# Attention, a softplus network and four experts on one core: attention steps placed by a table of slots, the first pair's network pass in fp32, a second set of buffers for the second pair

### Which function is being tuned?

```python
def _attn_ref(q, k, v, a_re, a_im):              # (2, 8, 768, 48) each
    mag = np.sqrt(a_re * a_re + a_im * a_im)
    scale = np.minimum(mag, 0.999) / (mag + 1e-06)
    a_re_n, a_im_n = (a_re * scale, a_im * scale)
    for t in range(S):
        ar, ai = (a_re_n[:, :, t, :, None], a_im_n[:, :, t, :, None])
        new_re = ar * S_re - ai * S_im
        new_im = ar * S_im + ai * S_re
        kv = np.einsum('bhd,bhe->bhde', k[:, :, t], v[:, :, t])
        S_re, S_im = (new_re + kv, new_im)
        y[:, :, t] = np.einsum('bhd,bhde->bhe', q[:, :, t], S_re)
    return y

def _moe_ref(x, w_in, w_out):                    # (1536, 384), (384, 2048), (2048, 384)
    h = x @ w_in
    g = np.maximum(h, 0.0) + np.log1p(np.exp(-np.abs(h)))
    return g @ w_out

def _moe2_ref(x, domain_probs, w1, w2):          # 4 experts, 384 -> 1024 -> 384
    p = domain_probs / (domain_probs.sum(-1, keepdims=True) + 1e-09)
    for e in range(E):
        out += p[:, e:e + 1] * (np.maximum(x @ w1[e], 0.0) @ w2[e])
    return out
```

### What was edited?

Every step of attention gets a name and a slot of its own from a table, which may differ by pair and by chunk. Pair 0 starts 56 slots ahead of its network tiles, pair 1 starts 72 ahead of its own, pair 2 starts 52 ahead, the others 36. Pair 1 works in buffers of its own. The softplus tiles of pair 0 use the weights as loaded, x and the activations in fp32: one product in place of three. Low halves of the weights lie in the memory of the raw weights and are made after the outputs of pair 0 that read them, high halves partly so. At the end of a pair the network's result is copied out of PSUM as it is, by ScalarE (two thirds) and VectorE (one third), and split later; the attention steps of that slot go ahead of the next pair's first outputs.

```diff
-LEAD = 30
-SPAN = 29
+LEADS = (56, 72, 52, 36, 36, 36)
...
-HI_STAGE = (3, 3, 6, 8, 10, 11, 12, 15, 15, 19, 20, 22, 23, 24, 25, 26)
-LO_STAGE = (6, 6, 9, 11, 11, 13, 18, 19, 20, 22, 23, 24, 26, 27, 28, 29)
...
+STAGES = dict(
+    sq=2, m2=3, lnm2=3, rmag=3, mag0=4, magerr=4, lneps=5, mag=6, halfmin=6, absre=6, logr=6, den=6, row_l=7, lnden=6,
+    rden0=7, denerr=7, rden=8, sum_l=(7, 7), tan=8, neg=10, e_l=(7, 8), end_l=(8, 9), trig=10, atan=10, signed=11,
+    theta=12, row_p=12, k_e=10, q_e=15, sum_p=(13, 14), frac=(13, 16), sin=16, q=(17, 20), k=(17, 19), turn=(19, 26),
+    score=(20, 27), second=(21, 29), inter=((21,) * 2 + (22,) * 6, (30,) * 4 + (31,) * 4), intra=((22,) * 1 + (23,) *
+    5 + (24,) * 2, (31,) * 1 + (32,) * 1 + (33,) * 6), ys=(24, 33), kv=(25, 34), x=(25, 34), log=10)
...
+STAGES_OF = {
+    0: dict(
+        sq=(0, 2), m2=(1, 3), lnm2=(0, 4), rmag=(2, 5), lneps=(3, 7), mag0=(5, 8), magerr=(6, 12), halfmin=(1, 8),
+        logr=(5, 12), mag=(6, 13), absre=(8, 11), den=(11, 15), lnden=(13, 16), rden0=(15, 17), denerr=(16, 16),
+        rden=(18, 20), tan=(20, 20), neg=(12, 18), sum_l=(1, 13), e_l=(14, 17), end_l=(19, 22), trig=19, log=31,
+        atan=(21, 22), signed=(21, 25), theta=(21, 25), k_e=(17, 26), q_e=(24, 25), sum_p=(21, 22), frac=(25, 25),
+        sin=(23, 25), q=(25, 27), k=(26, 27), turn=(31, 34), score=(31, 35), second=(34, 36), intra=((35,) * 8, (37,)
+        * 8), ys=(35, 39), x=(36, 41), kv=(41, 41)),
+    1: dict(
+        sq=3, m2=5, lnm2=5, rmag=6, mag0=10, magerr=15, lneps=8, mag=15, halfmin=8, absre=15, logr=21, den=15,
+        row_l=27, lnden=17, rden0=17, denerr=19, rden=21, sum_l=(36, 40), tan=25, neg=23, e_l=(39, 40), end_l=(43,
+        45), trig=-1, atan=25, log=-1, signed=29, theta=35, row_p=38, k_e=50, q_e=39, sum_p=(42, 48), frac=(46, 46),
+        sin=51, q=(50, 54), k=(50, 56), turn=(56, 62), score=(58, 63), second=(59, 65), inter=((59,) * 8, (66,) * 5 +
+        (68,) * 3), intra=((59,) * 3 + (60,) * 5, (68,) * 8), ys=(60, 68), kv=(62, 69), x=(62, 69)),
...
+HI_SLOT = (-46, -35, -34, -29, -25, -18, -10, -8, -6, 14, 15, 15, 21, 23, 24, 28)
+LO_SLOT = (3, 6, 6, 7, 9, 9, 9, 12, 14, 16, 17, 20, 25, 25, 28, 29)
...
+def at(p, s, name, c=None):
+    stage = STAGES_OF.get(p, STAGES)[name]
+    return s == (stage if c is None else stage[c])
...
+        second = [spare_h[:, i * B * DM:(i + 1) * B * DM].rearrange("p (b d) -> p b d", b=B) for i in range(6)] + [
+            xl_raw[:, i, PT:PT + B * DM].rearrange("p (b d) -> p b d", b=B) for i in range(KC)]
...
-            return [(p, g - (SF * p - LEAD)) for p in range(PAIRS) if 0 <= g - (SF * p - LEAD) < SPAN]
+            stages = [(p, g - SF * p + LEADS[p]) for p in range(PAIRS)]
+            return [(p, s) for p, s in stages if 0 <= s < LEADS[p] + LAG]
...
+                if s == 1 and p == 1:
+                    load(w_ar, ar, 1, "ld_ar")
+                    load(w_ai, ai, 1, "ld_ai")
...
+                if s == 8 and p == 1:
+                    load(w_k, kn, 1, "ld_k")
+                    load(w_q, qn, 1, "ld_q")
...
+                w0, w1, w2, w3, w_g, _, w_ar, w_ai, _ = work(p)
+                for cs, n in steps(p, s, "sq"):
+                    landed(act, "ld_ar", p, cs)
+                    wait(act, "sin", before(p))
+                    wait(act, "absf", before2(p))
+                    if p > 1:
+                        act.wait_ge(done["end_p"], 16 * (p if p > 2 else 1))
+                    act.activation(w0[:, cs, :], w_ar[:, cs, :], ACT.Square).then_inc(done["re2"], 1)
+                    landed(act, "ld_ai", p, cs)
+                    wait(act, "cos", before(p))
+                    act.activation(w1[:, cs, :], w_ai[:, cs, :], ACT.Square).then_inc(done["im2"], 1)
...
+                        if p == 1:
+                            wait(act, "k_im", 4)
+                            wait(act, "q_im", 4)
+                            act.wait_ge(done["end_p"], 32)
+                        if p:
+                            act.copy(xh[:, :, tok(p, c)], rows(bank_of(p, 10 + u)[:, 0:DM])).then_inc(done["xh"], 1)
+                        else:
...
-                    act.copy(xh[:, :, p * PT:(p + 1) * PT], rows(o_s[:, 0:KC * PT])).then_inc(x2_hi, 1)
+                    act.copy(xl_raw[:, 0:2, p * PT:(p + 1) * PT], o_s[:, 0:2 * PT].rearrange("p (k t) -> p k t", k=2)
+                             ).then_inc(x2_raw, 1)
...
                     act.activation(geh[:, g % NG, :], h_bank[g % NH][:], ACT.Relu).then_inc(g_hi, 1)
+                if g > SF and g % SF == LAG + 3 and g <= S_TILES + LAG + 3:
+                    p = g // SF - 1
+                    act.wait_ge(x2_raw, 2 * p + 2)
+                    act.copy(xh[:, :, p * PT:(p + 1) * PT], xl_raw[:, :, p * PT:(p + 1) * PT]).then_inc(x2_hi, 1)
...
             def lo_piece(j):
                 dve.wait_ge(w_hi, j + 1)
+                dve.wait_ge(o_done, j + 1)
                 dve.tensor_tensor(wl[:, j % RING, :], w_raw[:, j % RING, :], wh[:, j % RING, :].bitcast(F32),
                                   ALU.subtract).then_inc(w_lo, 1)
...
-                dve.scalar_tensor_tensor(sp[:, g % NH, :], h_bank[g % NH][:, 0:PT], 0.0, sp[:, g % NH, :], ALU.max,
-                                         ALU.add).then_inc(h_read, 1)
+                dst = sp[:, g % NH, :]
+                if g < SF:
+                    dst = g_raw[:, g % NG, :]
+                    if g >= NG:
+                        dve.wait_ge(o_done, g - NG + 1)
+                dve.scalar_tensor_tensor(dst, h_bank[g % NH][:, 0:PT], 0.0, sp[:, g % NH, :], ALU.max, ALU.add
+                                         ).then_inc(h_read, 1)
 
             def shares():
...
+                if g > SF and g % SF == LAG and g <= S_TILES + LAG:
+                    p = g // SF - 1
+                    dve.wait_ge(o_done, (p + 1) * SF)
+                    dve.tensor_copy(xl_raw[:, 2, p * PT:(p + 1) * PT], o_s[:, 2 * PT:3 * PT]).then_inc(x2_raw, 1)
...
-                if g > SF and g % SF == LAG and g <= S_TILES + LAG:
+                for p, s in stages_at(g):
+                    attention(p, s)
+                if g > SF and g % SF == LAG + 8 and g <= S_TILES + LAG + 8:
                     p = g // SF - 1
                     dve.wait_ge(x2_hi, p + 1)
                     cols = slice(p * PT, (p + 1) * PT)
-                    dve.tensor_tensor(xl[:, :, cols], rows(o_s[:, 0:KC * PT]), xh[:, :, cols].bitcast(F32),
+                    dve.tensor_tensor(xl[:, :, cols], xl_raw[:, :, cols], xh[:, :, cols].bitcast(F32),
                                       ALU.subtract).then_inc(x2_lo, 1)
...
-                if s == 6:
-                    for c in range(B):
-                        if p:
+                w0, _, _, w3 = work(p)[:4]
+                for c in range(B):
+                    if at(p, s, "sum_l", c):
+                        if p > 1:
                             wait(pe, "row_l", p)
-                            wait(pe, "ys" if c else "am1", 2 * p - 1)
+                            wait(pe, "am1" if c else "am0", 2 * p - 1)
+                        elif p:
+                            wait(pe, "row_l", p)
+                            wait(pe, "kt0" if c else "xl", 1)
                         else:
                             wait(pe, "logr", c + 1)
-                        pe.matmul(bank_of(p - 1, 9 + c)[:, 0:DM], tri, t3[:, c, :], start=True, stop=True
+                        pe.matmul(bank_of(p - 1, 7 + c)[:, 0:DM], tri, w3[:, c, :], start=True, stop=True
                                   ).then_inc(done["sum_l"], 1)
...
                         wait(pe, "xl", 2 * p + 2)
-                        if p == 0:
-                            wait(pe, "state", 2)
                     if p == 0:
+                        pe.wait_ge(loaded_w[j], 32)
+                    elif p == 1:
                         pe.wait_ge(w_lo, j + 1)
...
                 for k in range(KC):
+                    if g < SF:
+                        mm = pe.matmul(dst, first_of(w_raw, j)[:, k, :], xl_raw[:, k, cols], start=k == 0,
+                                       stop=k == KC - 1)
+                        continue
                     pe.matmul(dst, w_l[:, k, :], xh[:, k, cols], start=k == 0, stop=False)
                     pe.matmul(dst, w_h[:, k, :], xl[:, k, cols], start=False, stop=False)
                     mm = pe.matmul(dst, w_h[:, k, :], xh[:, k, cols], start=False, stop=k == KC - 1)
...
                     if f == 0 and p:
-                        pe.wait_ge(x2_lo, p)
+                        pe.wait_ge(x2_raw, 2 * p)
+                    elif f == 0:
+                        wait(pe, "state", 2)
...
+                if g < SF:
+                    pe.wait_ge(h_read, g + 1)
+                    for i in range(KC):
+                        mm = pe.matmul(dst[i], second_of(w_raw, j)[:, i * P:(i + 1) * P], g_raw[:, g % NG, :],
```

(134 more changed lines are left out.)

466 lines of the change are left out of this document (224 added, 242 removed).

### What does the profiler show before the change?

The page is one execution under the profiler, slowest core; times in us unless marked ns, Lnnn a source line. Parts: engine busy times, 40 slices in busy tenths (PEclk is TensorE's granted clock), DMA queues, the critical chain, the costliest instruction groups (busy, mean ns, idle before and its releaser), DMA issues.

```text
span 850.0 us, 11104 instructions
## 1 busy us (share of the span) xinstructions
PE 765.1 (90%) x4436; PEld 670.0 (79%) x4436; DVE 378.8 (45%) x698; ACT 348.2 (41%) x646; POOL 87.1 (10%) x44
## 2 busy tenths in 40 slices
PE   1575989789799799799999999999999999999996
PEld 0464989789788798799998787787887877877874
DVE  5778656567657567644763212212222122122122
ACT  7665675666665855654752311131112311111110
POOL 0000000000000000000332400043012511010110
PEclk9996988999899998999999999999999999999998
DMA  9401101101101100000314102300032000000111
GB/s 315 155 1 56 39 20 38 38 5 53 38 1 57 38 1 20 1 1 1 122 30 145 43 1 69 105 1 13 0 97 77 1 12 13 1 13 0 50 38 40
DMA packets 41488, 37.15 MB, mean 44 GB/s; under 512 B 2808, under 2 KB 39896, under 8 KB 41432
## 3 DMA queue, kind: packets, MB, share of 16 engines
q1 hardware_dynamic: 41432, 36.39, 13.6%
HBM read 33.98 MB, written 2.38 MB: 43 GB/s over the span
## 4 chain that ended last, share of the span: by engine, by line
PE 68%; DVE 13%; ACT 11%; issue 6%; SPq 1%; DMA 1%; ACTq 0%; DVEq 0%
PE h_bank L1044 9%; PE h_bank L1046 9%; PE h_bank L1045 9%; PE x_bank L1078 7%; PE x_bank L1072 7%; PE x_bank L1069 7%; PE o_s L1069 3%; PE o_s L1072 3%; PE o_s L1078 3%; PE x_bank L949 2%; PE x_bank L1009 2%; PE x_bank L1003 2%; DVE yo L871 2%; DVE sp L840 2%; DVE t L699 2%
## 5 line engine op out<-in xcount | busy, mean ns | idle before, releaser
L1044 PE MATMUL h_bank<-xh,wl 128*128 128x256 f32 (+1 forms) x576 | 204.0, 354 | 7.3 <-DVE sp L845 7.2
L893 DVE SCALAR_TENSOR_TENSOR gel<-h_bank,geh 128x512 fp32r<-128x512 f32 x96 | 66.4, 692 | 307.5 <-ACT geh L687 307.5
L1046 PE MATMUL h_bank<-xh,wh 128*128 128x256 f32 (+1 forms) x576 | 196.7, 341 | 0.0
L1045 PE MATMUL h_bank<-xl,wh 128*128 128x256 f32 (+1 forms) x576 | 196.5, 341 | 0.0
L687 ACT ACTIVATE geh<-h_bank 128x512 fp32r<-128x512 f32 x96 | 57.4, 598 | 315.6 <-PE x_bank L1078 308.8
L1044 PEld LDWEIGHTS h_bank<-xh,wl 128*128 128x128 f32 x576 | 112.2, 195 | 21.5 <-DVE sp L845 7.3
L1045 PEld LDWEIGHTS h_bank<-xl,wh 128*128 128x128 f32 x576 | 112.2, 195 | 12.5 <-issue 0.3
L1046 PEld LDWEIGHTS h_bank<-xh,wh 128*128 128x128 f32 x576 | 112.0, 194 | 11.3
L546 POOL TENSOR_TENSOR wl<-w_raw,wh 128x768 fp32r<-128x768 f32 x32 | 58.9, 1843 | 576.7 <-ACT wh L662 576.7
L1069 PE MATMUL x_bank<-geh,wl 128*128 128x512 f32 x276 | 84.4, 401 | 2.8
L678 ACT ACTIVATE sp<-sp 128x256 f32<-128x256 f32 x96 | 40.0, 417 | 114.0 <-DVE sp L840 113.5
(11 more groups left out here) (112 smaller groups left out, 950.8 us busy)
## 6 DMA issues: line engine op xcount, KB each, us to landing
w_raw<-weights SPq DMA_DIRECT2D x96, 192.0 KB, 3.4
share<-shares SPq DMA_DIRECT2D x12, 256.0 KB, 3.2
b_ai<-im_rows SPq DMA_DIRECT2D x5, 384.0 KB, 3.4
b_ar<-re_rows SPq DMA_DIRECT2D x5, 384.0 KB, 3.7
b_k<-k_rows SPq DMA_DIRECT2D x5, 384.0 KB, 3.3
b_q<-q_rows SPq DMA_DIRECT2D x5, 384.0 KB, 3.9
b_v<-v_rows SPq DMA_DIRECT2D x5, 384.0 KB, 3.2
out_t<-acc SPq DMA_DIRECT2D x8, 192.0 KB, 2.4
```

Source lines behind the costliest of these rows:

```text
L893: dve.scalar_tensor_tensor(gel[:, g % NG, :], h_bank[g % NH][:], 0.0, geh[:, g % NG, :].bitcast(F32), ALU.max, ALU.subtract).then_inc(ge_l ...
L1044: pe.matmul(dst, w_l[:, k, :], xh[:, k, cols], start=k == 0, stop=False)
L1045: pe.matmul(dst, w_h[:, k, :], xl[:, k, cols], start=False, stop=False)
L1046: mm = pe.matmul(dst, w_h[:, k, :], xh[:, k, cols], start=False, stop=k == KC - 1)
```

### What were the times without the change?

| | |
|---|---|
| time, median of 3 runs | 849.63 us (848.66 to 852.19) |
| profiled execution, its own time | 852.25 us |
| profiled execution, span | 850.0 us |
| TensorE (PE) busy | 765.1 us, 90% |
| VectorE (DVE) busy | 378.8 us, 45% |
| ScalarE (ACT) busy | 348.2 us, 41% |
| GpSimd (POOL) busy | 87.1 us, 10% |
| first hidden product of the softplus network | at 72.9 us |
| last hand-over of the softplus network's result (line 884) | at 447.3 us |

### Did it help?

Run time went down by 6.5%.

The kernel takes 794.89 us, median of 4 runs (794.13 to 795.52), against 849.41 us before: a ratio of 0.9352, 95% interval 0.933 to 0.9375, so 54.5 us less. The forecast was 829 us with a range of 813 to 843. The profiled execution took 795.52 us, its span is 793.3 us, and TensorE is busy for 742.7 us of it.

A forecast was written before the change was run, and what follows sets the result against it. The prediction took TensorE to bound the kernel where the change acts: 849.6 - 12 (start) - 4.5 (clock) - 9 (boundaries) + 7 (fp32) = 831 us, and 829 with a denser order in later pairs; range 813 to 843.

The forecast's parts named there:

- TensorE bounds the stretch: Softplus phase: TensorE busy 339.83 of 373 us at clock 0.93, so only its idle time and slow clock can be won.
- The start: Before the first network tile: pair 1's own buffers and low splits moved off VectorE start the network 10 to 13 us sooner.
- The 4.5 us of clock: At the network's start: 4 to 5 us back from a TensorE clock that doesn't fall.
- The pair boundaries: Next pair's outputs waited 12.0 us for x's low half; a plain copy by two engines, attention ahead, returns about 9 us.
- A little of the clock's loss in the later pairs: Later pairs: the denser order may take off a little clock loss, moving the forecast from 831 to 829 us.
- fp32 in pair 0: Pair 0's 16 tiles: six fp32 products take 2.58 us against 2.16 for 18 fp32r products, 7 us more in all.
- The way to a slower kernel: Softplus phase: splits in busy slots stall tiles, new gaps cancel the gains, fp32's 7 us stay: 856 us; chance of slower 0.07.

The follow-up runs named there:

- experiments 5 and 6: Kernel before with all attention 4 slots sooner: 850.62 us; kernel after with four more ScalarE table loads ahead of each of five pair boundaries: 826.20 us.

### Why was the prediction right in its direction and too small?

**The main cause.** The largest part of the gain that undoing one step of the change gives back, and most of the 34 us by which the forecast fell short, is the spreading of the attention steps over the slots of the network's tiles. With the chunk steps (turned q and k, scores, state and value products, copies) of the last four pairs lumped again into single slots, and the rest as changed, the kernel took 815.25 us in place of 794.89: 20.4 of the 54.5 us. No instruction went away for it. The three middle pairs, which took 201.5 us before and 167.0 after, take 186.8 us with the lumps back; of these 19.8 us, 13.4 are idle time of TensorE and 6.4 busy time at a lower clock. Spreading the steps in the old kernel, with nothing else changed, was not tried.

**How a lump costs.** ScalarE and VectorE work through their instructions in order, with the tiles' softplus steps behind the attention steps of the slot before. In the kernel before, around 255 us (timelines of VectorE, ScalarE and TensorE below), VectorE had three products of 0.96 us in a row ahead of a tile's first step, and ScalarE stood idle for 3.35 us waiting for that step; its copy of kt followed, and TensorE waited 2.07 us for that:

```profile
253.36 0.96 DVE L749 TENSOR_TENSOR t<-t 128x768 f32<-128x768 f32 x1 [3.73 <-ACT t L618]
254.35 0.96 DVE L699 SCALAR_TENSOR_TENSOR t<-t 128x768 f32<-128x768 f32 x1
255.34 0.96 DVE L754 TENSOR_TENSOR t<-b_ai,t 128x768 f32<-128x768 f32 x1
256.22 0.42 DVE L840 TENSOR_SCALAR sp<-h_bank 128x256 uint32<-128x256 uint32 x1
```

```profile
256.67 0.42 ACT L678 ACTIVATE sp<-sp 128x256 f32<-128x256 f32 x1 [3.35 <-DVE sp L840]
...
257.83 0.57 ACT L651 COPY kt<-x_bank 96x512 f32<-96x512 f32 x1
```

```profile
258.45 2.08 PE L949 MATMUL x_bank<-qt,kt 96*128 96x128 f32 x8 [2.07 <-ACT kt L651]
```

These three products belong to the angles of the next pair, which the table spreads as well. The run with the chunk steps lumped leaves them spread, and this wait stays away in it; so the rows show how a lump reaches TensorE, and not the wait that the 20.4 us were made of. The Trainium skill, in "PSUM — Partial Sum Buffer", section "Engine vs sequencer instructions", says that "ScalarE/VectorE/GpSimdE queues are strict FIFO"; the rows above agree.

With four table loads (5.1 us) added on ScalarE just ahead of each of five pair boundaries, the changed kernel rose by 31.3 us to 826.20 us, 1.2 times their length, although ScalarE was busy only 68% of the phase. The Trainium skill, in "ScalarE: Activation LUTs", section "What ACT_TABLE_LOAD costs", gives about 1283 ns for one load and a drain of about 1380 ns behind it. The trace shows the 1283 ns; the added loads start 1.29 us apart and the next copy follows the last of them directly, so no drain shows there.

**That TensorE bounds the stretch and that its idle time and slow clock are to be won** was right. The sum as a whole had the start 12 us sooner and the softplus phase 8.5 us shorter (4.5, 9 and 2 us less, 7 us more); measured were 18.4 and 38.7 us. The waits in the phase fell from 32.9 to 10.0 us. At a mean clock of 0.93 over 373.6 us, an estimated 26 us were lost before; at 0.98 over 334.9 us, 7 us after.

**The start: 10 to 13 us sooner forecast, 18.4 us measured.** The direction was right, the size too small, and its reasons were only partly tested. The forecast gave the gain to pair 1's own buffers and to the low splits that left VectorE. With the splits alone moved, the old kernel's first product came only 4.2 us sooner, and the kernel took 856.11 us, 6.3 more than its counterpart. With pair 1's steps held back in the changed kernel, the start slipped by 3.5 us and the time by 2.5. Between 60 and 73 us the old kernel had VectorE busy for 12.29 of 13 us, with pair 1's angles and low splits in one queue; what of the remaining start comes from the buffers and what from the order of steps in the table is open. The 4.5 us of clock that were forecast with it are near: the first pair's tiles ran at 0.97 over 82.0 us in place of 0.89 over 81.4, an estimated 6.5 us less lost. But the clock did fall at the new start too, to 0.83 between 60 and 70 us, behind a wait of 3.9 us.

**The pair boundaries: 9 us forecast from the new hand-over.** This step failed. It read the wait for the low half of x as the price of the hand-over. With the new hand-over alone in the old kernel the time was 853.71 us against 849.77, no gain: the wait moved, 13.6 us, to ScalarE's copies of the turned q. Putting the old hand-over back into the changed kernel cost 4.2 us (799.10 us), and 4.2 us again with the lumps back (819.45 against 815.25). So the hand-over is worth 4 us in the changed kernel, lumps or not, and nothing in the old one. Which other part of the change makes the difference was not tried.

**"A little of the clock's loss in the later pairs": 2 us.** This is the term that was mis-sized most. It left out that the table spreads the steps of every pair, which was in the diff, and so both the other waits and the clock behind them: the waits fell by 22.9 us, and an estimated 19 us of clock loss went with them, against 9 and 6.5 us forecast. Keeping TensorE busy without useful work does not win that: filling the waits at four boundaries with products that nobody reads left the old kernel at 850.76 us against 849.77. Moving all attention 4 slots sooner, lumps and all, left it at 850.62 us against 852.09: the softplus phase was 12.7 us shorter, but began 8.8 us later.

**fp32 in pair 0: 7 us more forecast.** The row bears it out: 2.59 us per tile against 2.16, 6.9 us for 16 tiles; no run tried it alone. The Trainium skill, in "FP8 and Floating Point Precision", section "TensorE Precision Notes", says that true fp32 takes 4 passes through the array. The trace shows 0.43 us for a product of 256 columns, a third of 1.29 us, which is 3.6 times the 0.12 us of an fp32r product and so near to four.

**The way to a slower kernel**, splits in busy slots that stall the tiles, did not come about. It is real in the old layout, where moving them cost time, and with the lumps back in the new one TensorE waits 3.1 us for low halves of weights; in the changed kernel it waits for none.

**What stays open.** Lumped steps and old hand-over together give back 24.6 us, the sum of the two. Some 17 us of the rest are the start (56.0 against 72.9 us). The softplus phase is then still 15.8 us shorter than before (357.8 against 373.6), although fp32 adds 7. About 8 us lie in the fifth pair, which takes 51.5 us before, 43.8 after and 42.6 with the lumps back. With all attention 4 slots sooner it takes 43.2 us in the old kernel too, so this part seems to go with the longer leads, which leave fewer of TensorE's attention products in that pair. The other changes to the table (sums, angles, second pair, first pair) were not tried one by one.

### What carries over to other kernels?

When several engines walk one list of slots in order, try spreading the steps of the side work over the slots early; here it was worth 20 of 55 us. Utilisation of the feeding engines (68% for ScalarE here) does not show whether they are late; idle time of ScalarE that ends on VectorE and idle time of TensorE that ends on ScalarE do. Before crediting a wait to the instruction that it names, look at what stood ahead of that instruction in its queue: in the old kernel a cheaper hand-over only moved the wait. And when a shift of all the work leaves the time as it was, look at the start and at the single stretches: here 12.7 us won and 8.8 us lost stood behind it.

### What was not expected of the hardware?

Filling TensorE's 2.8 us waits with useless products kept its clock at 1.00 behind them in the profile and still gave no time: 850.76 us, ratio 0.9999 (0.9954 to 1.0044). The clock fell at the remaining waits of 2 us, to 0.61 to 0.80 in windows of 6 us, where the unfilled kernel shows 0.72 to 1.00.

The kernel before varied more from run to run (842.12 to 854.34 us in 13 runs beside experiments 5 and 6) than the changed one (794.13 to 795.52 in 4), whose phase hardly leaves the full clock.
